# Attention and two expert layers on one core: transposes of a tile kept together, score products behind them, loads of keys and queries asked for earlier

### What does this kernel compute?

```python
def _attn_ref(q, k, v):                      # (2, 8, 1152, 64) each, fp32
    q_pool = q.reshape(B, H, S // 2, 2, D).mean(axis=3)          # 576 rows per head
    scores = scale * np.matmul(q_pool, k.transpose(0, 1, 3, 2))  # 576 x 1152
    scores = scores - np.max(scores, axis=-1, keepdims=True)
    attn = np.exp(scores)
    attn = attn / (np.sum(attn, axis=-1, keepdims=True) + 1e-09)
    return np.matmul(attn, v)

def _moe_ref(x, domain_probs, w1, w2):       # 1152 x 512, 4 experts, hidden 1024
    p = domain_probs / (domain_probs.sum(-1, keepdims=True) + 1e-09)
    for e in range(4):
        out += p[:, e:e + 1] * (np.maximum(x @ w1[e], 0.0) @ w2[e])

def _moe2_ref(x, expert_emb, tau, w1, w2):   # 8 experts, one per row
    xn, en = rows of x and of expert_emb, each divided by (its norm + 1e-06)
    logits = xn @ en.T / tau                 # argmax picks the expert, softmax its weight
    out[mask] = gate_w[mask, None] * (np.maximum(x[mask] @ w1[e], 0.0) @ w2[e])
```

### What does the change do?

Ring rounds are of 4 and 4 blocks; the ninth block goes into unused columns (384 to 511) of the middle bank of the scores buffer that PE fills next. PE does all nine transposes of tile g and then all six score products of tile g+3. The transposes of the spread reciprocals also go into such columns (banks 0 and 2), one or two a tile in three tiles, and leave the ring. ACT copies the first round, DVE the second and, at the head of its next turn, the ninth block. SP asks for keys and queries of head n+2 right after V of head n. At the start the constants are loaded behind keys, queries and V, the first head's queries are asked for by ACT's queue, and PE runs 28 products of the identity ahead of the first scores. The norms of the expert embeddings, which used to come first, move into the first expert of the first layer, with buffers that share its memory.

```diff
 XT = FULL
-RPT = 3
-KPR = KT_N // RPT
+RB = 4
 AW = QS + XW
 
 HALF = QS // 2
 LEAD = 3
 V_STEP = (5, TPP)
-N_STEP = (2, 3)
+N_STEP = {2: ((0, 0), (1, 2)), 3: ((2, 0), (3, 2)), 4: ((FULL, 0),)}
+WARM = 28
+Y_DONE = 4
+N_DONE = sum(len(blocks) for blocks in N_STEP.values())
 SC = 3
 SW = SEQ // SC
 SCALE = 1.0 / (POOL * 8.0)
...
-            turns += [("T", g, r) for r in range(RPT)]
+            turns += [("T", g, 0), ("T", g, 1)]
             for s, when in enumerate(V_STEP):
                 if when % TPP == k and j >= when // TPP:
                     turns += [("V", j - when // TPP, s)]
-            if k in N_STEP and j:
-                turns += [("N", j - 1, N_STEP.index(k))]
-        turns += [("V", PAIRS - 1, 1), ("N", PAIRS - 1, 0), ("N", PAIRS - 1, 1)]
+        turns += [("V", PAIRS - 1, 1)]
...
             kind, i, r = turns[place[turn] - 2]
             if kind == "T":
                 eng.wait_ge(S[f"a_out{r}"], i + 1)
-            elif kind == "V":
+            else:
                 eng.wait_ge(S["o_low"], v_done(i, r))
                 eng.wait_ge(S["o_high"], v_done(i, r))
-            else:
-                eng.wait_ge(S[("y_main", "y_ready")[r]], i + 1)
+
+        def spare(g, c):
+
+            return scores[g % 2][:, c, SW:SW + P]
+
+        def halved(k, view):
+
+            return view if k != XT else view.rearrange("p i (h q) -> p i h q", h=2)
 
         def turn_view(g, r):
 
-            view = bank(("T", g, r))[:, 0:KPR * P].rearrange("p (i q) -> p i q", q=P)
-            return view if g % TPP != XT else view.rearrange("p i (h q) -> p i h q", h=2)
+            return halved(g % TPP, bank(("T", g, r))[:].rearrange("p (i q) -> p i q", q=P))
+
+        def last_view(g):
+
+            return halved(g % TPP, spare(g + LEAD, 1).rearrange("p (i q) -> p i q", q=P))
+
+        def spread_blocks(g):
+
+            j, k = g // TPP, g % TPP
+            return N_STEP[k] if j and k in N_STEP else ()
...
-            sp.dma_start(domr[:], dom).then_inc(S["consts_in"], 16)
-            sp.dma_start(embr[:], emb).then_inc(S["consts_in"], 16)
-            sp.dma_start(taub[:], tau).then_inc(S["consts_in"], 16)
-
-            def load_kq(n, s):
+            def load_k(n, s):
                 for half in (slice(0, DH), slice(DH, P)):
                     sp.dma_start(rawK[s][half, :], kT[n]).then_inc(S[f"kq_in{s}"], 16)
+
+            def load_q(n, s):
+                for half in (slice(0, DH), slice(DH, P)):
                     sp.dma_start(rawQ[s][half, :, :], qT[n].rearrange("d (f q) -> d f q", f=POOL)) \
                         .then_inc(S[f"kq_in{s}"], 16)
+
+            def load_kq(n, s):
+                at_least(sp, S["k_lo"], n - 1)
+                at_least(sp, S["q_sum"], n - 1)
+                load_k(n, s)
+                load_q(n, s)
 
             def load_v(n, s):
                 sp.dma_start(V[s][:], vr[n].rearrange("p (t d) -> p t d", d=DH)).then_inc(S[f"v_in{s}"], 16)
                         sp.dma_start(raw[:, st * d:st * (d + 1), :], parts[:, st * d:st * (d + 1), :]) \
                             .then_inc(S[f"raw{name}_in{d}"], 16)
 
-            for s in range(2):
-                load_kq(s, s)
-                load_v(s, s)
+            load_k(0, 0)
+            load_kq(1, 1)
+            load_v(0, 0)
+            load_v(1, 1)
+            sp.dma_start(domr[:], dom).then_inc(S["consts_in"], 16)
+            sp.dma_start(taub[:], tau).then_inc(S["consts_in"], 16)
+            load_kq(2, 0)
+            load_kq(3, 1)
             load_weights(w1, w2, 0, None)
             for n in range(2, NH):
-                s = n % 2
-                sp.wait_ge(S["k_lo"], n - 1)
-                sp.wait_ge(S["q_sum"], n - 1)
-                load_kq(n, s)
                 sp.wait_ge(S["o_ready"], n - 1)
-                load_v(n, s)
+                load_v(n, n % 2)
+                if n + 2 < NH:
+                    load_kq(n + 2, n % 2)
 
             sp.wait_ge(S["fill_ready"], 1)
             for t in range(SLOTS + 2):
                 sp.dma_start(rows[t * P:(t + 1) * P, :], filler[:]).then_inc(S["rows_filled"], 16)
+            sp.wait_ge(S["x_lo"], PAIRS)
+            sp.dma_start(embr, emb).then_inc(S["emb_in"], 16)
             with sp.Fori(1, E1) as e:
                 load_weights(w1, w2, e, e)
...
                     pe.wait_ge(S["exp_ready"], g + 1)
                 turn = ("T", g, r)
                 bank_free(pe, turn)
-                for i in range(KPR):
-                    kt = KPR * r + i
+                for i in range(RB):
+                    kt = RB * r + i
                     last = pe.transpose(bank(turn)[:, i * P:(i + 1) * P], a[g % 3][:, kt * P:(kt + 1) * P], ident[:])
-                last.then_inc(S["t_ready"], 1)
+                last.then_inc(S[f"t_ready{r}"], 1)
+
+            def transpose_last(g):
+
+                pe.wait_ge(S["exp_ready"], min(g + 2, TPP * PAIRS))
+                if g + LEAD >= TPP * PAIRS:
+                    pe.wait_ge(S["a_out2"], g - 1)
+                kt = KT_N - 1
+                pe.transpose(spare(g + LEAD, 1), a[g % 3][:, kt * P:(kt + 1) * P], ident[:]).then_inc(S["t_ready2"], 1)
 
             def times_v(j, s):
 
                 newest = TPP * j + (XT, TPP - 1)[s] + 1
-                for r in range(RPT):
+                for r in range(3):
                     pe.wait_ge(S[f"a_out{r}"], newest)
                 pe.wait_ge(S[f"v_in{s}"], 16 * (j + 1))
...
-            def spread_rinv(j, part):
-
-                pe.wait_ge(S["spread_ready"], 2 * (j + 1))
-                turn = ("N", j, part)
-                bank_free(pe, turn)
-                for i, t in enumerate((range(FULL), (XT,))[part]):
-                    last = pe.transpose(bank(turn)[:, i * P:(i + 1) * P], spread[:, t * P:(t + 1) * P], ident[:])
-                last.then_inc(S["nb_ready"], 1)
+            def spread_rinv(g, chunk):
+
+                for t, c in spread_blocks(g):
+                    if c == chunk:
+                        pe.wait_ge(S["spread_ready"], 2 * (g // TPP))
+                        pe.transpose(spare(g + LEAD, c), spread[:, t * P:(t + 1) * P], ident[:]) \
+                            .then_inc(S["nb_ready"], 1)
 
...
-            pe.wait_ge(S["emb_step"], 3)
-            for d in range(DT):
-                last = pe.transpose(ring[0][:, d * E2:(d + 1) * E2], embn[:, d * P:(d + 1) * P],
-                                    ident[0:E2, 0:E2])
-            last.then_inc(S["en_t"], 1)
-            pe.wait_ge(S["en_ready"], 1)
+            for i in range(WARM):
+                pe.matmul(ring[1][:, 0:P], ident[:], ident[:], start=True, stop=True)
             for g in range(LEAD):
                 score_part(g, range(SC))
 
             for g in range(TPP * PAIRS):
                 j, k = g // TPP, g % TPP
-                for r in range(RPT):
-                    transpose_round(g, r)
-                    if g + LEAD < TPP * PAIRS:
-                        score_part(g + LEAD, (r,))
+                ahead = g + LEAD < TPP * PAIRS
+                transpose_round(g, 0)
+                transpose_round(g, 1)
+                transpose_last(g)
+                if ahead:
+                    score_part(g + LEAD, range(SC))
+                    spread_rinv(g, 0)
+                    spread_rinv(g, 2)
                 for s, when in enumerate(V_STEP):
                     if when % TPP == k and j >= when // TPP:
                         times_v(j - when // TPP, s)
-                if k in N_STEP and j:
-                    spread_rinv(j - 1, N_STEP.index(k))
             pe.wait_ge(S["x_lo"], PAIRS - 1)
             pe.wait_ge(S["exp_ready"], TPP * PAIRS)
+            pe.wait_ge(S["a_out2"], TPP * PAIRS)
             for f in range(2):
                 up_tile(0, 0, f)
             times_v(PAIRS - 1, 1)
-            spread_rinv(PAIRS - 1, 0)
-            spread_rinv(PAIRS - 1, 1)
+            pe.wait_ge(S["spread_ready"], 2 * PAIRS)
+            for t in range(FULL):
+                last = pe.transpose(L2[1][:, t * P:(t + 1) * P], spread[:, t * P:(t + 1) * P], ident[:])
+            last.then_inc(S["nb_ready"], N_DONE - 1)
+            pe.transpose(L2[0][:, 0:P], spread[:, FULL * P:], ident[:]).then_inc(S["nb_ready"], 1)
             for f in range(2, L1_BANKS):
                 up_tile(0, 0, f)
 
...
-            act.wait_ge(S["consts_in"], 48)
-            act.activation(embn[:], embr[:], ACT.Square, accum_out=embnorm[:, 0:1]).then_inc(S["emb_sq"], 1)
-            act.wait_ge(S["emb_sq"], 1)
-            act.activation(embnorm[:, 1:2], embnorm[:, 0:1], ACT.Sqrt).then_inc(S["emb_sqrt"], 1)
-            act.wait_ge(S["en_t"], 1)
-            copy(enT[:].rearrange("p d e -> p (d e)"), ring[0][:, 0:DT * E2]).then_inc(S["en_ready"], 1)
+            for half in (slice(0, DH), slice(DH, P)):
+                act.dma_start(rawQ[0][half, :, :], qT[0].rearrange("d (f q) -> d f q", f=POOL)) \
+                    .then_inc(S["kq_in0"], 16)
...
```

(141 more changed lines are left out.)

6 lines of the change are left out of this document (3 added, 3 removed).

### What does the profiler show before the change?

How to read it: one execution, slowest core, us unless ns; L and a number is a source line. 1 busy time by engine, 2 the same in 40 slices (tenths; PEclk the granted TensorE clock), 3 DMA queues, 4 the chain that set the end, 5 groups by cost and what they waited for, 6 DMA issues and landing times.

```text
span 960.8 us, 12962 instructions
## 1 busy us (share of the span) xinstructions
PE 858.0 (89%) x4660; PEld 728.7 (76%) x4661; DVE 410.3 (43%) x639; ACT 314.4 (33%) x516; POOL 208.3 (22%) x179
## 2 busy tenths in 40 slices
PE   4889789798887899999999999999999329999996
PEld 3767667576676598989998999889888328877885
DVE  4656547565574451414123422332130502498225
ACT  4534335343453340303121211122031402476223
POOL 4464644745444110000000000000000221033112
PEclk9989989998998999999999999999999559999999
DMA  8432252222527320112002200220000070296510
GB/s 259 131 83 63 62 123 58 67 69 55 123 62 221 88 69 20 34 54 88 1 1 88 87 0 0 87 88 1 1 1 1 30 266 33 76 341 223 199 42 24
DMA packets 30104, 79.81 MB, mean 83 GB/s; under 512 B 4007, under 2 KB 4007, under 8 KB 30064
## 3 DMA queue, kind: packets, MB, share of 16 engines
q1 hardware_dynamic: 27104, 70.58, 24.4%
q0 software_dynamic: 2960, 8.68, 2.6%
HBM read 69.52 MB, written 10.78 MB: 84 GB/s over the span
## 4 chain that ended last, share of the span: by engine, by line
PE 76%; DVE 10%; issue 5%; DMA 3%; POOL 2%; ACT 2%; DVEq 1%; SPq 1%; POOLq 0%
PE L L378 21%; PE L L433 21%; PE ring L353 8%; PE L L538 7%; PE scores L326 6%; PE ring L340 5%; PE L L512 5%; DVE negmax L732 5%; DVE aT L737 2%; DMA xr<-sorted_rows 1%; ACT a L571 1%; POOL sorted_rows L1054 1%; DMA rawQ<-in_qT 1%; PE L L520 1%; DMA out<-o,destc 1%
## 5 line engine op out<-in xcount | busy, mean ns | idle before, releaser
L326 PE MATMUL scores<-KT,QTh 128*128 128x384 f32 x240 | 108.6, 453 | 35.5 <-issue 24.4
L378 PE MATMUL L<-xTh,w1h 128*128 128x384 f32 x384 | 130.9, 341 | 2.5 <-DVE w1l L698 2.5
L378 PE MATMUL L<-xTh,w1l 128*128 128x384 f32 x384 | 130.6, 340 | 0.0
L378 PE MATMUL L<-xTl,w1h 128*128 128x384 f32 x384 | 130.5, 340 | 0.0
L340 PE MATMUL ring<-ident,a 128*128 128x128 f32 x648 | 113.8, 287 | 14.5 <-DVE y L698 10.8
L617 ACT ACTIVATE hh<-L 128x384 fp32r<-128x384 f32 x96 | 46.8, 491 | 206.5 <-PE L L378 206.5
L433 PE MATMUL L<-w2h,hh 128*128 128x512 f32 x288 | 114.2, 396 | 0.0
L433 PE MATMUL L<-w2l,hh 128*128 128x512 f32 x288 | 113.8, 395 | 0.0
L433 PE MATMUL L<-w2h,hl 128*128 128x512 f32 x288 | 113.7, 395 | 0.0
L340 PEld LDWEIGHTS ring<-ident,a 128*128 128x128 f32 x648 | 83.5, 147 | 39.2 <-DVE y L698 15.3
L737 DVE COPY aT<-ring 128x384 f32<-128x384 f32 x144 | 77.4, 554 | 72.8 <-PE ring L340 68.9
(11 more groups left out here) (161 smaller groups left out, 1289.2 us busy)
## 6 DMA issues: line engine op xcount, KB each, us to landing
raw<-in_v SPq DMA_DIRECT2D x48, 512.0 KB, 5.5
raw<-in_w SPq DMA_DIRECT2D x32, 512.0 KB, 5.0
rawK<-in_kT SPq DMA_DIRECT2D x32, 288.0 KB, 5.5
rawQ<-in_qT SPq DMA_DIRECT2D x32, 288.0 KB, 6.1
sorted_rows<-filler SPq DMA_DIRECT2D x19, 257.0 KB, 5.6
V<-in_vr SPq DMA_DIRECT2D x16, 288.0 KB, 2.9
xr<-sorted_rows POOLq DMA_DIRECT2D x15, 257.0 KB
out<-o,destc POOLq DMA_INDIRECT x13, 2.8
```

The lines of the kernel that those rows point to most:

```text
L326: last = pe.matmul(scores[g % 2][:, c, 0:SW], Q[s][:, cols], KT[s][:, keys], start=(n == 0), stop=(n == 2 * len(heads) - 1))
L378: last = pe.matmul(L1[i % L1_BANKS][:, 0:CW], w[:, d, wf], x[:, cols], start=(n == 0), stop=(n == 3 * DT - 1))
```

### How long did it take before?

| what | value |
|---|---|
| time, median of 3 runs | 961.25 us (961.16 to 963.19) |
| the profiled execution | 962.71 us, its span 960.8 us |
| PE busy over the span | 858.0 us (89%) |
| DVE busy / ACT busy | 410.3 us (43%) / 314.4 us (33%) |
| first score product starts | 13.49 us |
| first transposes of a tile start | 20.63 us |
| last transposes of a tile start | 323.48 us |
| first product of the expert layer starts | 323.78 us |

### What was expected?

Attention was taken to set the time, its late load the largest loss and DVE next; tiles, V and extras summed to 253 to 260 us instead of 303, plus 3 us at the start: 914 us, range 903 to 930.

### Faster or slower?

Run time went down by 6.8%.

The kernel before took 962.2 us (961.16 to 963.19, now 4 runs), the changed one 895.91 us (895.72 to 897.92, 4 runs): ratio 0.9316, 95% interval 0.9297 to 0.9335. The forecast was 914 us, 903 to 930. The direction was right, and the gain, 66 us, was larger than the 31 to 58 us that the range allowed.

A forecast was written before the change was run, and what follows sets the result against it.

The forecast's parts named there:

- The main cause of the gain: Attention: the late load of the second head's keys and queries; asked for a head earlier, all 24.4 us of PE stops go.
- The step that failed: Attention without stops: 166 to 173 us of tiles, 73.4 us of V, some 14 us of extras, 253 to 260 us.
- Behind that DVE is next: Attention tiles: after the stops DVE sets the pace, at about 2.3 us a tile, against PE's 2.05 us.
- The pace of a tile: Attention: 72 tiles at 2.3 to 2.4 us each are 166 to 173 us.
- V: Attention: the products with V take 73.4 us in the sum.
- The extras: Attention: extra fifth-tile products, reciprocals and handoffs take some 14 us.
- The slow clock: Attention, behind each PE stop: part of it goes with the stops; the first product there took 0.66 us.
- The reciprocals: Attention: taking them out of the ring removes up to 10.8 us of waits for y.
- The order: Attention: keeping a tile's transposes together costs little; scores end a little later, but the maximum needs all six anyway.
- The expert layers stay as they are: Expert layers, after the attention: no change in time expected.
- The start: Start of the kernel: 3 us gained by queries on a second queue and nothing ahead of the keys.
- One way to a slower time: Attention: six scores behind nine transposes leave PE, DVE and ACT waiting in turn, 3.9 us a tile, 968 us; slower 0.03.

### Why was the prediction right in its direction and short in its size?

The changed kernel took 895.9 us where 962.2 us were measured before, and 914 us (903 to 930) had been forecast. The main cause of the gain was named rightly: keys and queries of the second head of a pair were asked for too late. PE stood still seven times for up to 3.9 us before the fifth tile's scores, 24.4 us in all. With the early loads put into the old kernel alone, it took 924.1 us, and the attention (first to last transposes) shrank by 38.1 us, from 302.9 to 264.8 us: 23.1 us less of PE's idle time, and 14.9 us less of its busy time for the same products, at a granted clock of 0.99 instead of 0.94. With the late loads put back into the changed kernel it took 930.4 us.

**The step that failed** is the sum of what remains once the stops are gone. It put VectorE next ("Behind that DVE is next") and charged all 72 tiles its pace, 2.3 to 2.4 us each, then 73.4 us of products with V and 14 us of extras: 253 to 260 us for the attention, the middle 256.6. It took 240.3 us. Three terms were too large:

- The pace of a tile, by 8.8 us. VectorE's price was right (2.32 us measured), but it does not bind in every tile. VectorE works without a break for about four tiles and then stands idle while PE multiplies with V, for 2.7 us each time, so it catches up there. Measured from start to start a tile takes 2.23 us (160.4 us for the 72), between PE's own 2.03 us and VectorE's 2.32 us.
- V, by 5.7 us. The 73.4 us count all sixteen products. The last one lies behind the last transposes, outside the stretch that was forecast, and the others take 4.51 us each from start to start: 67.7 us.
- The extras, by 1.8 us. Extra score products and transposes of reciprocals take 12.2 us.

From the 256.6 us 914 us does not follow quite either: with the 3 us of the start the sum ends at 908 to 915 us, and the forecast took the upper part of it.

**The slow clock** was named, but had no term of its own. The sum was built from prices at the full clock, so the step above took its end for granted: the granted clock was 0.94 over the attention before and 0.99 after.

**The reciprocals** were judged nearly rightly: up to 10.8 us of waits for y were to go. With early loads and rounds of 4, 4 and 1 already in and the score products still between the rounds, moving them to free columns shortens the attention by 8.9 us (260.1 to 251.2): 12.2 us of waits for y go, and waits for the exponential grow by 5.5 us.

**The order** was said to cost little. It gained 10.9 us in the attention (251.2 to 240.3), and undone in the changed kernel it cost 10 us (906.1 us). PE needs the next scores buffer after eight transposes instead of four, when the exponential has nearly always freed it: 10.0 us of waits for ScalarE disappear. But this holds only once the reciprocals are out of the ring. With them in the ring the order costs 1.9 us; in the old kernel with early loads, where the ring also has rounds of three, it costs 15 us (939.7 against 924.1 us). The forecast saw neither side of it. The whole 62.5 us of the attention, in this sequence of steps: early loads 38.1, rounds of 4, 4 and 1 with the ninth block out of the ring and the new start 4.7, reciprocals 8.9, order 10.9. In another sequence the last two would have other shares.

**"The expert layers stay as they are"** was wrong by 5 us. The products of the first layer run 2.5 us faster, because the embedding's norm tile, now allocated ahead of the attention's buffers, moves the weights by 16 bytes: with such a shift alone in the old kernel 376.2 us of them became 373.2. And the routing is 2.6 us shorter: the embedding's square root, moved into the first expert, leaves its table loaded, so the 1.28 us load ahead of the row norms goes, PE no longer stops there and keeps its clock. An unused square root at that place in the old kernel gave the same 9.3 us instead of 11.9. The Trainium skill (ScalarE: Activation LUTs, "What ACT_TABLE_LOAD costs") gives about 1283 ns for the load itself, and the traces agree: five loads of 1,283 ns before, three after. The same section adds a drain of about 1380 ns to every switch; the trace shows none at this place, where the square root starts 0.02 us behind the load, and the measurement decides. The same page ("Table sets: the hidden batching unit") says that cheap functions such as relu and copy are in every set. The traces agree with that too: between the early square root and the norms ScalarE does relu, copy and square, and no load stands there.

**The start** was right: 3 us forecast, 2.6 us measured. The 28 identity products are not what brings it; without them the first transposes start 0.5 us later and the kernel took 896.8 us. Which of the other edits at the start brings it was not tried.

**The end of the attention** was not looked at, and gave back 3.7 us. VectorE copies the last tile's ninth block behind two pieces of weights, and PE stands still for 6.1 us and then runs at the lower clock (granted 0.50 from 262 to 268 us). With the product with V moved ahead and the weights behind the last copies the kernel took 889.5 us (ratio to before 0.9233, 0.9212 to 0.9255), faster than both.

One way to a slower time had been given: six score products bunched behind nine transposes leave the engines waiting in turn, 3.9 us a tile, 968 us in all. The changed kernel takes 2.23 us a tile and does not show it. (With V and the extras added as in the forecast's main sum, 3.9 us a tile would be 368 us of attention, 65 us more than before; how 968 us came from it is not said.) Waits in turn are real in the old ring, but small: there the order lengthens the attention by 14.9 us, 0.2 us a tile.

### What carries over to other kernels?

When a stop goes, price what remains from two sides, over a whole period, here a pair of heads. The work of the busiest engine alone is the lower bound: PE's nine tiles at 2.03 us, two products with V and the extras are 28.9 us. The slower engine's pace in every tile, with the other engine's extra work added in full, is the upper one: 32.1 us as forecast. Measured were 30.7 us, since buffers let the slower engine catch up, but not always in time. Then take out of the sum what lies outside the stretch. Count a stop of PE with the slow clock behind it: here 23.1 us less of idle time brought 14.9 us of clock with it. And test parts of a change in company as well as alone: the order of transposes and products was worth anything from +15 to -11 us, depending on what else held the ring's banks.

### What did the runs show of the hardware?

Stops of PE of up to 3.9 us, seven in the attention, went with a granted clock of 0.94 there; in the changed kernel with late loads, stops of up to 3.4 us went with 0.95; seven stops of up to 2.3 us, in the old kernel with the new order, which is slower per tile, went with 0.99. That last kernel had 18 us more of small waits for copies and y than the kernel before and as much idle time of PE in all (46.8 against 45.9 us), and still ended 10 us earlier: its idle time lay in more and shorter pieces, and PE was busy 10.4 us less for the same products.

A shift of the expert weights and what lies behind them by 16 bytes changed the pace of the first layer's products of 384 columns. They start every 173.5 ns on average in all nine kernels with the shift and every 176.7 ns in all five without; 960 of them lie between the first and the last product with w2, and there 3 us went. The products of 512 columns kept their 233 ns. Why the address matters to the ones and not to the others, and which of the shifted tensors it is, was not tried.
